# Turning attention probabilities by VectorE blocks and a DRAM round trip instead of TensorE transposes

**Profiler page.** How to read it: one execution, slowest core, us unless ns; L and a number is a source line. 1 busy time by engine, 2 the same in 40 slices (tenths; PEclk the granted TensorE clock), 3 DMA queues, 4 the chain that set the end, 5 groups by cost and what they waited for, 6 DMA issues and landing times.

```text
span 472.5 us, 7680 instructions
## 1 busy us (share of the span) xinstructions
PE 463.2 (98%) x3020; PEld 398.7 (84%) x3020; DVE 209.3 (44%) x342; ACT 148.6 (31%) x357; POOL 145.1 (31%) x154
## 2 busy tenths in 40 slices
PE   8899999999999999999999999999999999999996
PEld 6557888788888888888888889898998988999995
DVE  6764757554444544664379425143212421221112
ACT  3845456454355545332212131110210111110110
POOL 3789696443254323452357503000000000000000
PEclk9999999999999999999999999999999999999999
DMA  8999642022221002222324112021111111020002
GB/s 296 293 310 262 195 124 75 15 88 67 66 69 33 2 1 82 77 86 89 90 76 116 25 25 72 1 69 24 26 17 43 36 25 26 6 68 0 0 1 67
DMA packets 43634, 35.98 MB, mean 76 GB/s; under 512 B 22672, under 2 KB 33616, under 8 KB 43600
## 3 DMA queue, kind: packets, MB, share of 16 engines
q1 hardware_dynamic: 43168, 35.11, 26.5%
q10 hardware_dynamic: 432, 0.40, 0.2%
HBM read 29.10 MB, written 3.15 MB: 68 GB/s over the span
## 4 chain that ended last, share of the span: by engine, by line
PE 92%; POOL 3%; DMA 3%; DVE 1%; issue 1%; SPq 0%; ACT 0%; POOLq 0%
PE psum L1276 28%; PE psum L1278 28%; PE psum L1277 27%; DMA VW<-in_vwin 3%; PE psum L1353 2%; PE psum L1315 2%; PE psum L1336 2%; POOL Wa L459 1%; PE psum L1295 1%; PE psum L1472 1%; POOL Xr L451 1%; DVE X L1268 0%; PE psum L1322 0%; POOL Pr L440 0%; PE psum L1367 0%
## 5 line engine op out<-in xcount | busy, mean ns | idle before, releaser
L1276 PE MATMUL psum<-xkr,Wa 128*128 128x384 f32 x320 | 109.3, 341 | 0.9 <-POOL Wa L459 0.9
L1278 PE MATMUL psum<-xkr,Wa 128*128 128x384 f32 x320 | 107.9, 337 | 0.0
L1277 PE MATMUL psum<-xkr,Wa 128*128 128x384 f32 x320 | 107.4, 336 | 0.0
L1262 DVE SCALAR_TENSOR_TENSOR hid<-psum,hid 128x384 fp32r<-128x384 f32 x48 | 26.8, 558 | 119.2 <-ACT hid L894 119.2
L894 ACT ACTIVATE hid<-psum 128x384 fp32r<-128x384 f32 x48 | 23.6, 491 | 176.4 <-PE psum L1278 176.4
L1276 PE MATMUL psum<-Wa,hid 128*128 128x512 f32 x192 | 77.3, 403 | 0.0
L1278 PE MATMUL psum<-Wa,hid 128*128 128x512 f32 x192 | 75.9, 395 | 0.0
L1277 PE MATMUL psum<-Wa,hid 128*128 128x512 f32 x192 | 75.5, 393 | 0.0
L1276 PEld LDWEIGHTS psum<-xkr,Wa 128*128 128x128 f32 x320 | 60.1, 188 | 4.5 <-issue 1.5
L1277 PEld LDWEIGHTS psum<-xkr,Wa 128*128 128x128 f32 x320 | 60.2, 188 | 2.6
L1278 PEld LDWEIGHTS psum<-xkr,Wa 128*128 128x128 f32 x320 | 60.0, 188 | 0.0
(11 more groups left out here) (110 smaller groups left out, 642.9 us busy)
## 6 DMA issues: line engine op xcount, KB each, us to landing
RawA<-in_w SPq DMA_DIRECT2D x5, 1024.0 KB, 12.0
RawA<-in_w SPq DMA_DIRECT2D x20, 256.0 KB, 2.7
VW<-in_vwin SPq DMA_DIRECT2D x16, 288.0 KB, 5.6
KT<-in_k SPq DMA_DIRECT2D x8, 400.0 KB, 4.5
Vnat<-in_vnat SPq DMA_DIRECT2D x8, 384.0 KB, 8.2
out_x<-X SPq DMA_DIRECT2D x12, 256.0 KB, 2.9
QT<-in_q SPq DMA_DIRECT2D x14, 192.0 KB, 5.0
RawT<-in_w SPq DMA_DIRECT2D x10, 256.0 KB, 3.9
```

Source lines behind the costliest of these rows:

```text
L1262: dve.scalar_tensor_tensor(hid[:, slot, 1, :], bank[n % 2][:, 0:TT], 0.0, hid[:, slot, 0, :].bitcast(F32), ALU.max, ALU.subtract).then_inc ...
L1276: pe.matmul(dst, left[0], right[0], start=start, stop=False)
L1277: pe.matmul(dst, left[0], right[1], start=False, stop=False)
L1278: return pe.matmul(dst, left[1], right[0], start=False, stop=stop)
```

**Old kernel.**

| what | before |
|---|---|
| time, median of three | 473.72 us |
| profiled execution, its own time and span | 474.32 us, span 472.5 us |
| TensorE matmul busy | 463.2 us (98%), 3020 matmuls |
| VectorE, ScalarE, GpSimd busy | 209.3, 148.6, 145.1 us |
| TensorE busy, 0 to 12, 12 to 24, 24 to 36, 36 to 60 us | 9.90, 10.12, 11.78, 23.01 us |
| TensorE busy, 60 to 300 us | all 240 us |
| VectorE busy, 36 to 60, 60 to 84, 84 to 110, 110 to 140 us | 14.87, 15.67, 13.87, 14.65 us |
| DMA share and rate, 36 to 60, 60 to 84, 84 to 110 us | 0.75 at 220 GB/s, 0.33 at 98, 0.22 at 62 |
| median from issue to landing, QT of 192 KB | 5.0 us |
| granted TensorE clock, all stretches | 1.00 |

**Computes.**

```python
# local-window attention plus block summaries: B 2, H 8, S 768, D 64
k_sum = k.reshape(B, H, 24, 32, D).max(axis=3)
v_sum = v.reshape(B, H, 24, 32, D).mean(axis=3)
scores_l = where(abs(i - j) < 16, scale * q @ k.T, -1e9)
scores_s = scale * q @ k_sum.T + log(32)
a = softmax(concat([scores_l, scores_s]))
x = (a @ concat([v, v_sum])).reshape(B, 768, 512)
# channel mix over the sequence
x_prev = shift(x, 1)
xk, xr = mu_k * x + (1 - mu_k) * x_prev, mu_r * x + (1 - mu_r) * x_prev
x = sigmoid(xr @ w_r) * (relu(xk @ w_k) ** 2 @ w_v)          # w_k 512x1024
# token mixing, then channel mixing
u = x + (relu(x^T @ w_tok1) @ w_tok2)^T                      # 768 -> 256 -> 768
out = u + relu(u @ w_ch1) @ w_ch2                            # 512 -> 1536 -> 512
```

**Patch.** For groups 5 to 15 (the sixth to the sixteenth) the six transposes and their copies out of PSUM go. VectorE turns each 32x32 square of the probabilities (padded to 128 columns) into `pblk`; four DMAs write it to DRAM, and one reads it back to `PTs` with the squares in their turned places, 393 KB each way; `attend` waits for that read. The mask matmuls of these groups go too; VectorE adds a mask from SBUF to the scores in PSUM, and GpSimd makes this mask in six more instructions in the prologue. The order of all engines and of the DMA queue is written out anew up to tile 3: scores of groups 7 to 15 come earlier, and each `attend` later after its scores.

```diff
@@ -51,6 +51,9 @@
     SCALE = 1.0 / math.sqrt(D)
     NG = 16
     PRE = 5
+    SPREAD = 5
+    QB = 32
+    NB = P // QB
-        Pr = [sb(f"Pr{z}", [P, 2, SL, KC + 1], scope=att) for z in range(2)]
-        PTs = [sb(f"PTs{z}", [KC, 2, TT], scope=att) for z in range(2)]
+        Pr = [sb(f"Pr{z}", [P, 2, SL, P], scope=att) for z in range(2)]
+        PTs = [sb(f"PTs{z}", [P, 2, TT], scope=att) for z in range(2)]
+        pblk = sb("pblk", [P, NB, 2 * SL, QB], scope=att)
+        turned = nc.dram_tensor("turned", (NG - SPREAD, NB, QB, NB, 2 * SL * QB), F32, kind="Internal").ap()
-        wmask = KW[0][0:QU, 0, 0:WIN]
+        wmask = KW[0][:, 0, 0:WIN]
+        maskf = sb("maskf", [P, HALVES, SL, KC], scope=att)
+            def write_blocks(n):
+
+                sp.wait_ge(p_blocked, n - SPREAD + 1)
+                for i in range(NB):
+                    sp.dma_start(turned[n - SPREAD, :, :, i, :].rearrange("j a x -> a j x"),
+                                 pblk[QB * i:QB * i + QB, :, :, :].rearrange("p j u b -> p j (u b)")).then_inc(p_written, 16)
+
+            def read_turned(n):
+
+                sp.wait_ge(p_written, 16 * NB * (n - SPREAD + 1))
+                sp.wait_ge(attended, n - 1)
+                sp.dma_start(PTs[n % 2][:, :, :].rearrange("p h q -> p (h q)"),
+                             turned[n - SPREAD].rearrange("j a i x -> (j a) (i x)")).then_inc(p_in[n % 2], 16)
...
+            load_k(sp, 5)
+            load_v(2)
             load_q(sp, 4)
-            load_v(2)
+            load_means(sp, 4)
...
+            write_blocks(5)
+            load_k(sp, 10)
+            load_q(sp, 8)
+            read_turned(5)
+            load_q(sp, 9)
             load_vnat(1, 2)
-            load_group(2)
-            load_means(sp, 5)
-            load_q(sp, 8)
             load_vnat(1, 3)
-            load_means(sp, 6)
-            load_q(sp, 9)
+            load_q(sp, 10)
+            load_v(7)
             load_means(sp, 7)
-            load_group(3)
-            load_v(6)
-            load_k(sp, 8)
...
-            const(pool.affine_select(out=wmask, in_=wmask, compare_op=ALU.is_ge, fill=FAR, base=-1,
-                                     pattern=[[1, WIN]], channel_multiplier=-1))
-            const(pool.affine_select(out=wmask, in_=wmask, compare_op=ALU.is_ge, fill=FAR, base=2 * NEAR - 1,
-                                     pattern=[[-1, WIN]], channel_multiplier=1))
+            for g in range(2):
+                part = wmask[QU * g:QU * g + QU, :]
+
+                const(pool.affine_select(out=part, in_=part, compare_op=ALU.is_ge, fill=FAR, base=-1,
+                                         pattern=[[1, WIN]], channel_multiplier=-1))
+                const(pool.affine_select(out=part, in_=part, compare_op=ALU.is_ge, fill=FAR, base=2 * NEAR - 1,
+                                         pattern=[[-1, WIN]], channel_multiplier=1))
             const(pool.memset(sel[:, :, :], 1.0))
 
             const(pool.affine_select(out=sel[:, :, :], in_=sel[:, :, :], compare_op=ALU.is_ge, fill=0.0, base=0,
                                      pattern=[[P, GU], [-BLK, BLK]], channel_multiplier=1))
             const(pool.affine_select(out=sel[:, :, :], in_=sel[:, :, :], compare_op=ALU.is_ge, fill=0.0,
                                      base=BLK - 1, pattern=[[-P, GU], [BLK, BLK]], channel_multiplier=-1))
+
+            const(pool.tensor_copy(maskf[:, :, :, 0:WIN].rearrange("p a s k -> p (a s) k"),
+                                   wmask.unsqueeze(1).broadcast_to([P, HALVES * SL, WIN])))
+            const(pool.memset(maskf[:, :, :, WIN:KC], math.log(BLK) * math.sqrt(D)))
+            const(pool.memset(maskf[0:QU, 0, 0, 0:NEAR], FAR))
+            const(pool.memset(maskf[QU:P, 1, SL - 1, WIN - NEAR:WIN], FAR))
...
@@ -588,7 +668,9 @@
             def exps(n, h):
                 if h == 0:
                     act.wait_ge(nm_made, n + 1)
-                    if n >= 2:
+                    if n >= SPREAD + 2:
+                        act.wait_ge(p_blocked, n - SPREAD - 1)
+                    elif n >= 2:
                         act.wait_ge(p_turned, 2 * (n - 1))
                     else:
                         act.wait_ge(dve_const, 3)
...
@@ -935,8 +1037,21 @@
                 dve.tensor_reduce(Kmax[:, p, :], KT[n % 3][:, NEAR:NEAR + S].rearrange("p (n j) -> p n j", j=BLK),
                                   AXX, ALU.max).then_inc(kmaxed, 1)
 
+            def add_mask(n):
+
+                first = pair_of(n)[0]
+                dve.wait_ge(scored, n + 1)
+                if n == PRE:
+                    dve.wait_ge(pool_const, POOL_CONST)
+                part = psum[:, first:first + 2, 0:SL * KC]
+                mask = maskf[:, bh(n)[1], :, :].rearrange("p s k -> p (s k)")
+                dve.tensor_tensor(part, part, mask.unsqueeze(1).broadcast_to([P, 2, SL * KC]), ALU.add).then_inc(masked, 1)
+
             def maxima(n):
-                dve.wait_ge(scored, n + 1)
+                if n < PRE:
+                    dve.wait_ge(scored, n + 1)
+                else:
+                    dve.wait_ge(masked, n - PRE + 1)
                 z = n % 2
                 if n >= 2:
                     dve.wait_ge(exped, 2 * (n - 1))
@@ -950,7 +1065,7 @@
                 dve.wait_ge(exped, 2 * n + 2)
                 if n >= 2:
                     dve.wait_ge(normed, 2 * (n - 1))
-                dve.tensor_reduce(rs[:, z, :].rearrange("p (h s) -> p h s", h=2), Pr[z][:, :, :, :],
+                dve.tensor_reduce(rs[:, z, :].rearrange("p (h s) -> p h s", h=2), Pr[z][:, :, :, 0:KC + 1],
                                   AXX, ALU.add).then_inc(summed, 1)
 
             def invert(n):
@@ -958,12 +1073,20 @@
                 dve.wait_ge(summed, n + 1)
                 dve.reciprocal(ri[:, z, :], rs[:, z, :]).then_inc(inverted, 1)
 
+            def blocks(n):
+
+                dve.wait_ge(normed, 2 * n + 2)
+                if n > SPREAD:
+                    dve.wait_ge(p_written, 16 * NB * (n - SPREAD))
+                dve.transpose(pblk[:, :, :, :].rearrange("p j u b -> p u j b"),
+                              Pr[n % 2][:, :, :, :].rearrange("p h s (j b) -> p (h s) j b", b=QB)).then_inc(p_blocked, 1)
+
             def turned_out(n):
 
                 dve.wait_ge(p_turned, 2 * n + 2)
                 if n >= 2:
                     dve.wait_ge(attended, n - 1)
-                dve.tensor_copy(PTs[n % 2][:, 1, :], bank[pt_bank(n, 1)][0:KC, 0:TT]).then_inc(pt_out1, 1)
+                dve.tensor_copy(PTs[n % 2][0:KC, 1, :], bank[pt_bank(n, 1)][0:KC, 0:TT]).then_inc(pt_out1, 1)
 
             def group_high(i):
                 at = GROUPS[i]
...
-            first_xr(1)
             first_mix(2)
+            maxima(4)
             first_xr(2)
+            first_mix(3)
             group_high(0)
-            maxima(4)
-            first_mix(3)
             first_xr(3)
             sums(4)
             invert(4)
             turned_out(4)
+            add_mask(5)
             maxima(5)
             group_high(1)
             k_square(0, 0)
             sums(5)
             k_low(0, 0)
             invert(5)
+            k_square(0, 1)
+            add_mask(6)
+            k_low(0, 1)
...
@@ -1291,7 +1438,7 @@
                     pe.wait_ge(r_gated, ST)
                 elif n > PRE:
                     pe.wait_ge(exped, 2 * n)
-                for h in range(2):
+                for h in range(2 if n < PRE else 0):
                     pe.matmul(bank[banks[h]][:, 0:SL * KC], lm[:, half, :],
                               mb[:, half, :, :].rearrange("p s k -> p (s k)"), start=True, stop=False,
                               skip_group_check=True)
@@ -1312,7 +1459,7 @@
                             right = KT[z][rows, w:w + WIN]
                         else:
                             right = KW[n % 2][rows, u, :]
-                        ins = pe.matmul(dst, left, right, start=False, stop=True, skip_group_check=True)
+                        ins = pe.matmul(dst, left, right, start=n >= PRE, stop=True, skip_group_check=True)
                 if n < DIRECT:
                     pe.wait_ge(kmaxed, kmax_count(n))
                     for s in range(SL):
@@ -1343,21 +1490,32 @@
                     pe.wait_ge(vw_means, n + 1)
                 else:
                     pe.wait_ge(vm_in[z], 16 * (n // 3 - (CB - 1 - z) // 3))
-                pe.wait_ge(pt_out0, n + 1)
-                pe.wait_ge(pt_out1, n + 1)
+                if n >= SPREAD:
+                    pe.wait_ge(p_in[n % 2], 16 * ((n - SPREAD) // 2 + 1))
+                    pe.wait_ge(o_kept, n)
+                    if n > PRE:
+                        pe.wait_ge(vm_made, 3)
+                    turns = PTs[n % 2][0:KC, :, :].rearrange("p h (x u b) -> p (h x) u b", x=2, b=QB)
+                else:
+                    pe.wait_ge(pt_out0, n + 1)
+                    pe.wait_ge(pt_out1, n + 1)
                 for s in range(SL):
```

(348 more changed lines are left out.)

543 lines of the change are left out of this document (186 added, 357 removed).

**Predicted.** The prediction took TensorE to bound the kernel, busy in all of 60 to 300 us; 473.7 us less 11.5 us of removed stream plus 2 us of waits and prologue gave 464.2 us, predicted as 464.0 us, range 459.5 to 470.0.

**Effect.** Change in run time: -1.5%.

The changed kernel takes 467.04 us (median; 465.71 to 467.50) against 473.70 us of the kernel before: a ratio of 0.9854, 95% interval 0.9830 to 0.9877. That is 6.7 us less. The profiled execution took 467.50 us, its span is 465.7 us.

What follows compares the result with a forecast made beforehand.

Steps and rivals of the forecast that it cites:

- The transposes: In TensorE's stream, three transposes stand 0.32 us ahead of the next matmul; removing 22 such batches was to save 7.0 us.
- The masks: In TensorE's stream, two mask matmuls hold 0.41 us until the scores begin; removing them in 11 groups was to save 4.5 us.
- VectorE's share: Per group VectorE loses a 0.56 us copy, gains a 0.9 us mask add and 1.1 us turn; 16 us in all.
- The round trip: DRAM trip from turn to attend, estimated at 10 us by the QT load's 5.0 us; most should hide behind products.
- 1 to 4 us of waits: Waits expected in place of those around the old turns, above all between 36 and 84 us.
- the 1.6 us: All that waits around the turns cost in the kernel before, as the prediction read its profile.
- the way to a slower kernel: Round trips reach TensorE late, 1.2 us a group or 13 us, plus late prologue: 476 us; chance of slower 0.10.
- The start: Before the third group's keys, GpSimd's longer prologue was to cost up to 1 us.
- 11.5 us less 2 us: Saving from transposes and masks leaving TensorE's stream, less an allowance for new waits and the prologue: 464.2 us.
- Its 2 us: Allowance in the sum for waits in place of those around the turns and for GpSimd's longer prologue.

**Why the prediction was right, and where its sum was off.**

The forecast was 464.0 us with a range of 459.5 to 470.0; the kernel took 467.04 us, ratio 0.9854 (0.9830 to 0.9877) to the kernel before. The direction and the main cause are as forecast; the start is not, and the range held because of its width. The cause: from the first k product on TensorE has no spare time, and 66 transposes and 22 mask matmuls left its stream. That stretch, up to the first transpose of tile 3, shrank from 194.3 to 184.0 us, and everything behind it kept its length to 0.1 us. With the six transposes a group put back, and nothing else, the stretch grew by 7.0 us; with the masks back on TensorE, by 2.7 us, each net of waits.

- The transposes, forecast at 7.0 us: 0.32 us for three, read off as the distance to the next matmul. Put back as six in one batch they cost 7.0 us. This term held.
- The masks, forecast at 4.5 us: mis-sized. The 0.41 us from the mask matmuls to the scores contains a step from one matmul shape to another, and without the mask the scores pay one of their own after the product (0.10 us). The mask costs 0.32 us by the timeline, and 0.27 us by the stretch (2.7 us for ten groups), so some 3 to 3.5 us for eleven. The forecast was 1.0 to 1.5 us too high. Transposes and masks together, 9.7 us by these two runs, leave 0.8 us of the stretch's 10.5 us net of waits. Read in the timelines instead, the 22 batches of three in the kernel before lengthen the stream by 7.4 us (0.30 to 0.35 us each, two of them by 0.49 us), and ten masks at 0.32 us by 3.2 us, together 10.6 us; so the 0.8 us is within what the two ways of reading differ by. The old turns broke into the products twice a group and not once, but no run put them back so.
- VectorE's share, forecast at 0.9 us for a mask add and 1.1 us for a turn: 0.91 and 0.97 us, and off the path: behind 46 us TensorE waited for VectorE nowhere. The engine's busy time rose by 8.6 us, where 16 us were forecast. The squares are turned and not the whole matrix, so a round trip has to put them in their places. The Trainium skill (VectorE: DVE Perf Modes, the section on the three transpose paths) says that VectorE transposes 32x32 blocks only. No run here tried a larger transpose on VectorE; the trace shows what the blocks bring with them: behind each turn of 971 ns stand four writes to DRAM of 1.9 us and a read of 3.3 us, medians.
- The round trip, forecast at 10 us from turn to attend and mostly hidden, with 1 to 4 us of waits in place of the 1.6 us that TensorE had waited around the turns. It takes some 7.6 us in the sixth group, at most 9.3 us in the ninth and some 10.5 us in the tenth, by what stands in the queue ahead of the read, and in the profiled execution no attend waits for it. So the length held, the waits came to nothing, and the way to a slower kernel, late reads in each group for 13 us in all, did not come about. The 1.6 us were misread as well: they lie between 12 and 17 us, in the first two groups, which the change leaves as they were. With each write made twice, three of eleven groups waited, 4.4 us in all, and the kernel took 471.9 us; so the trip is hidden, with nearly no room in the ninth group.
- The start, forecast to lose at most 1 us, and through GpSimd's longer prologue: this step failed, in its size and in its cause. The first k product began 3.4 us later. The prologue alone, added to the kernel before, left the time at 473.56 us (ratio 0.9999, 0.9973 to 1.0026). In its profiled execution the first attend (14.2 us) and the first k product (38.1 us) were no later than in the kernel before (14.6 and 39.2 us). What cost most is one place in the new DMA queue order: the load of the first k weights stood behind a load of block means, on which the queue waited 10.5 us, and was issued at 26.9 instead of 15.9 us. With that load moved ahead of the means the kernel took 464.9 us, 2.1 us less, and its traced last matmul came 3.0 us earlier. The Trainium skill (DMA: Bandwidth & Descriptors, the section on the anatomy of one DMA, written for the path by GpSimd) says that a semaphore wait of a DMA happens on the sequencer that issues it, not in the DMA engines. The trace of this queue, which SyncE issues, agrees: in the 4 us from 24 us on the DMA share was 0.31, where it was 1.06 in the kernel before, with 1 MB ready to be asked for.

The rest of the start goes with the clock. The profiled execution had TensorE at a granted clock of 0.50 (1.2 GHz) from 10 to 16 us, where that of the kernel before had 1.00; its first attend stood 3.1 us later, at 17.6 us, and part of this was made good behind it (the fourth attend only 1.8 us later). With the masks put back, and in another execution with the transposes put back, the clock was 1.00 in these 6 us and the first attend stood at 14.4 us, so the 3.1 us are the clock's and not the new order's. The queue's place cost time there too: the weights left at 23.6 us, 7.7 us later than in the kernel before, and 3.3 us earlier than in the changed kernel. What the clock costs the whole kernel stays open. The four runs of the changed kernel took 467.5, 467.4, 466.7 and 465.7 us at mean clocks of 0.991, 0.995, 0.996 and 0.999, which would make it up to 1.8 us; but with the load of weights moved the four took 464.5, 465.3, 466.1 and 463.6 us at 0.993, 0.995, 0.998 and 1.000, in no such order, and no run was made that holds the clock fixed.

Put together: 10.5 us gained in the stream net of waits, 0.3 us lost to a longer wait within it, 3.4 us lost ahead of it. The forecast had 11.5 us less 2 us, so it was 1.0 us too high on the gain and 1.7 us too low on the losses. Its 2 us were meant for waits of the new groups, which came to nothing, and for up to 1 us of prologue, which cost nothing that was measured; that they covered half of a loss of another kind was luck.

**What to carry to other kernels.**

Price what leaves a saturated engine's stream by the distance between its neighbours before and after, not by the distance to the next instruction alone: part of that distance is a step between shapes that whoever follows will pay. When the order of a DMA queue is written anew, look at every entry that waits for an engine and ask which loads stand behind it; here a wait for 72 KB of means held back 1 MB of weights on the critical chain. A trip through DRAM can carry work away from a full TensorE at no cost, as long as each consumer stands more than the whole trip behind the turn (7.6 us here where the queue was free, and 9.3 to 10.5 us where other entries stood ahead of the read).

**What the hardware showed that was not expected.**

- The lower granted clock came much more often in kernels with the new order. A mean clock of 0.995 or less stands in 17 of 32 runs of the changed kernel and its four variants, in 6 of 32 runs of the kernel before beside the variants, and in 3 of 10 runs of that kernel with the longer prologue. In the kernel before those 6 runs took 474.8 to 476.8 us, where the median of the 26 others is 473.4 us. Why the new order meets it more often was not tried.
- A late load can cost twice. In the profiled execution with the transposes put back TensorE waited 1.9 us for `Xr`, up to 34.1 us, behind the late weights, and the granted clock from 35 to 38 us was 0.52; there six matmuls of the r product took 4.50 us, where six took 2.84 us in the changed kernel. With the masks put back it was the same (a wait of 2.4 us, a clock of 0.52, 4.54 us). With each write to DRAM made twice the clock from 35 to 38 us stayed at 1.00 behind a wait of 1.9 us, so the wait does not always bring it.
- 44 more writes of 96 KB (4.3 MB), each write of the round trip made twice, cost TensorE at most 0.5 us outside the three attends that waited for them: the stretch grew by 4.8 us, and the waits are 4.4 us of it.
